# Moving VectorE's four sums for the hidden operands within each channel step

### What is the reference?

```python
def _moe2_ref(x, w_tok1, w_tok2, w_ch1, w_ch2) -> np.ndarray:
    xt = x.transpose(0, 2, 1)
    h = np.maximum(xt @ w_tok1, 0.0) @ w_tok2
    u = x + h.transpose(0, 2, 1)                     # 4 x 576 x 512
    h2 = np.maximum(u @ w_ch1, 0.0) @ w_ch2          # 512 -> 1536 -> 512
    return (u + h2).astype(np.float32)
```

### Which lines change?

In the steps 1 to 8 (`late`), the sums 3 and 4 of the step before, which stood ahead of the reads of up product 4 and 5, now stand behind the reads of product 5 (`take_c22`) and ahead of that of product 6 (`take_c12`). The sums 1 and 2 of the step itself, which stood behind `take_c12`, now stand behind the last output half (`out_half(j, 5, d)`) and ahead of `out_whole(j, 6)`. In the step 0 and in the last pass the order is as it was. What each sum computes and waits for is unchanged.

```diff
             for i in range(STEPS + 1):
                 j = i - 1
+                late = 0 < i < STEPS
...
-                if i:
+                if i and not late:
                     combine_h(j, 3)
                     combine_h(j, 4)
                 if i < STEPS:
                     take_c21(i)
                     for p in range(FP):
                         take_c22(i, p)
+                    if late:
+                        combine_h(j, 3)
+                        combine_h(j, 4)
                     take_c12(i)
                     if i == 0:
                         add_x(B - 1, 2 * KD - 2)
                         add_x(B - 1, 2 * KD - 1)
-                    combine_h(i, 1)
-                    combine_h(i, 2)
+                    if not late:
+                        combine_h(i, 1)
+                        combine_h(i, 2)
...
                         out_half(j, 5, d)
                         if i == STEPS - 1:
                             rest_h(i, d)
+                    if late:
+                        combine_h(i, 1)
+                        combine_h(i, 2)
                 if 0 < i < STEPS:
                     out_whole(j, 6)
```

### What does the profiler show before the change?

The page is one execution under the profiler, slowest core; times in us unless marked ns, Lnnn a source line. Parts: engine busy times, 40 slices in busy tenths (PEclk is TensorE's granted clock), DMA queues, the critical chain, the costliest instruction groups (busy, mean ns, idle before and its releaser), DMA issues.

```text
span 954.6 us, 17794 instructions
## 1 busy us (share of the span) xinstructions
PE 923.7 (97%) x6192; PEld 879.0 (92%) x6192; DVE 778.2 (82%) x1268; ACT 550.6 (58%) x1264; POOL 527.2 (55%) x566
## 2 busy tenths in 40 slices
PE   4999999999999999999999999999989999999996
PEld 3888989989989889999999999989989999999996
DVE  6899999998999979899999998544777777777785
ACT  5899999999999965444445444134332223322343
POOL 6787887887888251677777763039870222202230
PEclk9999999999999999999999999999999999999998
DMA  4233323332222100445555544506559684598303
GB/s 111 67 82 88 81 75 101 95 86 66 52 59 62 31 26 11 142 143 151 153 152 148 151 128 150 213 34 264 217 212 382 240 297 165 207 319 298 112 23 133
DMA packets 143706, 131.87 MB, mean 138 GB/s; under 512 B 67184, under 2 KB 123536, under 8 KB 143632
## 3 DMA queue, kind: packets, MB, share of 16 engines
q1 hardware_dynamic: 142736, 130.46, 42.1%
q10 hardware_dynamic: 896, 0.48, 0.2%
HBM read 87.56 MB, written 43.34 MB: 137 GB/s over the span
## 4 chain that ended last, share of the span: by engine, by line
PE 92%; DVE 2%; POOL 2%; issue 1%; ACT 1%; DMA 1%; SPq 0%; DVEq 0%; POOLq 0%; ACTq 0%
PE psum L995 20%; PE psum L997 19%; PE psum L996 19%; PE psum L963 9%; PE psum L945 8%; PE psum L983 7%; PE psum L977 5%; PE psum L934 1%; PE psum L922 1%; PE psum L1082 1%; POOL times_cos L737 0%; POOL times_sin L738 0%; DVE r L1805 0%; DMA out_dram<-staged 0%; PE psum L1218 0%
## 5 line engine op out<-in xcount | busy, mean ns | idle before, releaser
L1571 DVE TENSOR_REDUCE neg_max<-psum 128x1 f32<-128x576 f32 (+1 forms) x160 | 119.8, 749 | 4.8 <-PE psum L945 3.3
L1282 ACT ACTIVATE probs<-psum,neg_max 128x576 f32<-128x576 f32 (+1 forms) x160 | 118.5, 740 | 5.5 <-DVE neg_max L1571 3.8
L963 PE MATMUL psum<-ident,probs 128*128 128x128 f32 x800 | 113.9, 273 | 2.0 <-ACT pT_whole L1295 2.0
L945 PE MATMUL psum<-kT_hi,qT 128*128 128x288 f32 x320 | 101.1, 331 | 3.6 <-ACT probs L1282 2.0
L963 PEld LDWEIGHTS psum<-ident,probs 128*128 128x128 f32 x800 | 95.4, 140 | 9.3 <-DVE pT_lo L1588 5.0
L887 POOL TENSOR_TENSOR xT<-xT,down_copy 128x768 f32<-128x768 f32 x18 | 34.2, 1910 | 125.0 <-DVE xT L1857 124.9
L995 PE MATMUL psum<-h_op,w_slot 128*128 128x384 f32 x252 | 87.2, 346 | 6.8 <-DVE xT L1833 5.6
L945 PE MATMUL psum<-kT_lo,qT 128*128 128x288 f32 x320 | 90.7, 298 | 0.0
L995 PE MATMUL psum<-u_op,w_slot 128*128 128x384 f32 x252 | 85.3, 339 | 2.0 <-DVE c L1780 1.3
L997 PE MATMUL psum<-h_op,w_slot 128*128 128x384 f32 x252 | 85.8, 340 | 0.0
L996 PE MATMUL psum<-h_op,w_slot 128*128 128x384 f32 x252 | 85.7, 340 | 0.0
(11 more groups left out here) (169 smaller groups left out, 2935.6 us busy)
## 6 DMA issues: line engine op xcount, KB each, us to landing
u_op<-u_kept SPq DMA_DIRECT2D x42, 768.0 KB, 6.2
u_kept<-u_op SPq DMA_DIRECT2D x21, 768.0 KB, 3.2
w_slot<-up_w_kept SPq DMA_DIRECT2D x21, 512.0 KB, 7.1
w_slot<-down_w_kept SPq DMA_DIRECT2D x21, 512.0 KB, 4.9
raw_piece<-in_moe_w_ch_dram SPq DMA_DIRECT2D x96, 64.0 KB, 2.3
up_w_kept<-piece_hi SPq DMA_DIRECT2D x12, 448.0 KB, 2.8
up_w_kept<-piece_lo SPq DMA_DIRECT2D x12, 448.0 KB, 3.7
down_w_kept<-piece_hi SPq DMA_DIRECT2D x12, 448.0 KB, 2.8
```

What stands on the lines that cost most here:

```text
L945: ins = t.matmul(bank[:, x, 0:HALF], qT[i][:, tile * P:(tile + 1) * P], keys[:, x * HALF:(x + 1) * HALF], start=(n == 0), stop=(n == 1))
L963: ins = t.transpose(bank[:, at:at + P], probs[i][:, tile, at_key:at_key + P], ident[:, :])
L1282: a.activation(probs[i][0:m, tile, :].rearrange("p (x n) -> p x n", x=2), score_banks[(NT * kk + tile) % 2][0:m, :, 0:HALF], ACT.Exp, bias ...
L1571: d_.tensor_reduce(neg_max[0:m, at:at + 1], score_banks[at][0:m, :, 0:HALF], AX.XY, ALU.max, negate=True).then_inc(maxed, 1)
```

### What were the times without the change?

| | |
|---|---|
| time before, median of 3 runs | 956.33 us (954.64 to 957.77) |
| the profiled execution's own time | 956.44 us |
| its span | 954.6 us |
| TensorE busy (share of the span) | 923.7 us (97%) |
| VectorE busy | 778.2 us (82%) |
| ScalarE busy | 550.6 us (58%) |
| GpSimd busy | 527.2 us (55%) |
| mean granted TensorE clock, share of full speed | 0.994 |
| share of TensorE in the chain that ended last | 92% |
| steady channel steps, 740 to 860 us: TensorE, VectorE, GpSimd busy | 120.0, 90.9, 23.3 us |
| last stretch, 900 to 955 us: TensorE, VectorE, GpSimd busy | 45.9, 37.3, 9.2 us |

### What was predicted before the run?

The prediction took TensorE to bound the channel steps, so moved sums could win little. Its terms, 3.5 - 1.3 + 3, were summed as plus 5 us, giving 961.3 us, range 957.5 to 966.

### Faster or slower?

Change in run time: +0.43%.

| | before | after |
|---|---|---|
| median | 957.27 us (9 runs, 954.64 to 959.32) | 960.84 us (9 runs, 958.56 to 961.80) |
| ratio, 95% interval | | 1.0043 (1.0032 to 1.0053) |
| span of the profiled execution | 954.6 us | 959.0 us |
| TensorE, VectorE, GpSimd busy | 923.7, 778.2, 527.2 us | 927.7, 782.1, 532.9 us |
| mean granted TensorE clock | 0.994 | 0.991 |

0.0043 of 957 us is 4.1 us. The two medians of the table differ by 3.6 us, the two profiled spans by 4.4 us.

The account below looks back on a forecast made before the run.

Parts of the forecast that it names:

- Net 0.5 us per step, seven times, 3.5 us in all: Channel steps: late reads stall TensorE 0.6 to 1.0 us per step, the old 0.26 us wait vanishes; plus 3.5 us.
- Minus 1.3 us in step 1: Step 1: sums 3 and 4 no longer delay a read TensorE awaits 1.3 us; at most minus 1.3 us.
- Plus 3 us in the last step: Final chain: sums 1 and 2 move in ahead of 3 and 4; plus 1.9 us clear, near 3 with contention.
- The way to a faster kernel: VectorE precedes GpSimd, no step stalls, step 1 regains 3 us, end costs nothing: 953 us; faster by over 0.3%: 0.06.

### Why was the prediction right?

The forecast was 961.3 us, 5 us above the time before it; measured were 960.84 us and a loss of 0.43%, 4.1 us. The mechanism was the one named: VectorE's first two sums (1 and 2) in their new place meet GpSimd's additions, and TensorE waits for reads that come late. That the total came so near is in part chance, as the terms below show.

**The main cause.** The loss comes from the new place of sums 1 and 2: moved alone they cost 0.41% (ratio 1.0041, 1.0022 to 1.0060), about what the whole change costs. Of that, 2.19 us lie in the six steady channel steps (29.6 us each before) and 1.72 us in the last stretch, from the first copy of the last step's up products to the end. These sums read two SBUF tiles each, and in their new place, right behind the last output half, GpSimd is adding from SBUF too. The two take turns. Sum 2 took 2.42 us there against 0.96 us in its old place; VectorE's read of down product 6 and two low parts (what rounding leaves of an operand) moved back behind it, and the half of up product 2 was read only from 780.33 to 780.9 us in a step where TensorE's next matmul, which needs it, was due at 780.23. TensorE stood idle for 0.62 us there. Sum 2 before, then sum 2, GpSimd's two additions and TensorE's wait after:

```profile
790.13 0.96 DVE L1807 SCALAR_TENSOR_TENSOR h_t<-c,c 128x768 f32<-128x768 f32 x1
...
773.74 2.42 DVE L1807 SCALAR_TENSOR_TENSOR h_t<-c,c 128x768 f32<-128x768 f32 x1
...
771.11 4.22 POOL L887 TENSOR_TENSOR xT<-xT,down_copy 128x768 f32<-128x768 f32 x2 [21.84 <-DVE xT L1857]
...
781.02 0.41 PE L995 MATMUL psum<-u_op,w_slot 128*128 128x384 f32 x1 [0.62 <-DVE c L1770]
```

Such waits came in four of six steady steps, and the six became 2.19 us longer (2.15 us with sums 1 and 2 alone moved). With GpSimd's second addition cut to 8 of each 192 columns, and VectorE's order as it is after the change, sum 2 took 0.96 us, all six steps came back to 29.6 us and the time was 957.10 us (ratio to the kernel before 1.0014 instead of 1.0043). The Trainium skill, SBUF — State Buffer, section "Who interferes with whom", says that a VectorE instruction with two SBUF inputs contends with a GpSimd instruction that reads SBUF; the trace agrees, with 2.42 against 0.96 us.

**Net 0.5 us per step, seven times, 3.5 us in all: the mechanism was right, the count was not.** The four long steps lost 0.5 to 0.6 us each, as forecast (a new idle time of 0.5 to 0.6, and the old wait of 0.26 ahead of up product 4 gone). Two slips in this term cancelled. Counted from the step's first up copy, the half of up product 2 was read 0.94 us later than before, where the forecast's figures (about 2 us, less 0.85 us of free time) make 1.15; and TensorE needed it 0.3 us after its old end, not 0.5. But two of the six lost nothing. In those GpSimd's pair of additions took 3.81 us instead of 4.2, and the low part behind it 2.30 instead of 2.45 to 2.60, and VectorE came just in time. The same two steps had the shorter pairs before the change too, 3.17 and 3.16 us against 3.50 in the others; the forecast priced all seven by one step. Why these additions are shorter stays open. The seventh, in the last step, kept its length too: from its first up copy to the copy of its first down product it took 17.39 us against 17.28 before, with eight transposes of finished output (0.87 us) between up products 2 and 3, which give VectorE the time. So 2.2 us, not 3.5.

**Minus 1.3 us in step 1, from sums 3 and 4 no longer holding up the reads of products 4 and 5: that step failed.** The wait of 1.3 us did go. But the chain of step 1 hangs on GpSimd's preparation of the next block's operands and on ScalarE behind it, not on TensorE: TensorE came earlier to the output half of down product 2 and waited 3.5 us for it instead of 2.6, and this wait ended only 0.6 us earlier in the step (24.3 us after the step's first up copy, against 24.9). The chain of the kernel after there (start us, us, what):

```profile
695.84 2.30 POOL u_t L864
...
699.00 0.84 ACT h_op L1481
...
701.74 0.94 DVE xT L1857
702.69 0.47 DVE xT L1833
703.29 0.66 PE psum L995
```

Behind that wait TensorE's granted clock was 0.50 (1.2 GHz) from 704 to 708 us and 0.58 in the next; before, it was 0.50 to 0.52 from 704 to 707 and 0.77 in the next. So more matmuls came at the slow spacing, 0.32 us apart instead of 0.17, and the 0.6 us were lost again: the step took 36.46 us against 36.14. The 0.32 us between them is no sure cost of the change, for two other kernels with the same order in step 1 took 36.32 us (GpSimd's addition cut short) and 36.03 us (sums 1 and 2 of the last step put back). With sums 3 and 4 alone moved, the wait was 4.2 us, the step 37.06 us and the time 957.18 against 956.23 us, ratio 1.0006 (0.9986 to 1.0025). In none of the four is the 1.3 us won; the term comes to about nothing.

**Plus 3 us in the last step, where sums 1 and 2 now stand in the final chain ahead of sums 3 and 4: right in kind, too large.** The stretch became 1.72 us longer, and with those two sums of the last step alone put back it was 1.32 us shorter again. Over all profiled kernels it took 63.43 to 63.88 us in the three with the two sums in the new place there, and 61.78 to 62.46 us in the three with them in the old one. VectorE's timeline of the kernel after, in that stretch:

```profile
927.50 2.59 DVE L1807 SCALAR_TENSOR_TENSOR c<-c,r 128x768 f32<-128x768 f32 x1
930.19 0.96 DVE L1807 SCALAR_TENSOR_TENSOR h_t<-c,c 128x768 f32<-128x768 f32 x1
931.07 0.95 DVE L1857 TENSOR_TENSOR y<-psum,xT 128x768 f32<-128x768 f32 x1
932.40 2.34 DVE L1817 TENSOR_TENSOR h_op<-h_t,h_op 128x768 fp32r<-128x768 f32 x1 [0.38 <-ACT h_op L1481]
934.66 2.43 DVE L1805 TENSOR_TENSOR r<-r,h_t 128x768 f32<-128x768 f32 x1
937.02 0.95 DVE L1807 SCALAR_TENSOR_TENSOR c<-c,h_t 128x768 f32<-128x768 f32 x1
...
941.36 0.55 DVE L1833 TENSOR_TENSOR xT<-psum,xT 128x384 f32<-128x384 f32 x1
```

Counted from the last step's first up copy (892.82 us before, 895.50 after), the low part at L1817 ended at 34.5 us before and at 39.2 after, 4.8 us later. Sum 4 (the last L1807) then took 0.95 us instead of the 2.45 before, since GpSimd's additions were done by then (at 936.3 us): 1.5 us came back. The output half at L1833 started at 42.8 before and 45.9 after, 3.1 us later. That is the 3 us of the forecast, in part by chance: neither the 4.8 nor the 1.5 us that came back was in its sum. What it left out besides is TensorE's clock behind that half. TensorE's timeline of before, at the end of its wait for it:

```profile
936.26 0.66 PE L995 MATMUL psum<-h_op,w_slot 128*128 128x384 f32 x1 [2.98 <-DVE xT L1833]
936.72 0.52 PE L996 MATMUL psum<-h_op,w_slot 128*128 128x384 f32 x1
937.04 0.52 PE L997 MATMUL psum<-h_op,w_slot 128*128 128x384 f32 x1
...
939.94 1.03 PE L1218 MATMUL psum<-ident,y 128*128 128x128 f32 x8
```

And of after, at the same place (this view's window ends inside the eight transposes, so it counts six):

```profile
942.05 0.41 PE L995 MATMUL psum<-h_op,w_slot 128*128 128x384 f32 x1 [1.39 <-DVE xT L1833]
942.30 0.34 PE L996 MATMUL psum<-h_op,w_slot 128*128 128x384 f32 x1
942.48 0.34 PE L997 MATMUL psum<-h_op,w_slot 128*128 128x384 f32 x1
...
944.45 0.82 PE L1218 MATMUL psum<-ident,y 128*128 128x128 f32 x6
```

Before, the matmuls behind the wait came 0.32 us apart, and it took 3.7 us to the transposes (939.94 - 936.26); after, they came 0.17 us apart and it took 2.4 (944.45 - 942.05). That is 1.3 us back. In the kernel after the late sums had split the wait in two: 2.7 us for ScalarE's copies of the first down product, which stand behind a rounding that needs sum 2, and 1.4 us for the half. The half clock followed the first of these, as TensorE's stretches of after show (us, busy us (instructions), granted clock, DMA share, GB/s):

```profile
930.00:933.00 3.00, 0.30 (x3) 1.00 0.01 3
933.00:935.00 2.00, 2.00 (x10) 0.78 0.04 8
935.00:937.00 2.00, 2.00 (x10) 0.50 0.00 0
937.00:939.00 2.00, 2.00 (x13) 0.87 0.00 0
939.00:942.00 3.00, 1.66 (x13) 1.00 0.55 211
942.00:944.00 2.00, 1.95 (x10) 1.00 0.54 208
```

The slow matmuls at 933 to 938 us cost nothing there: VectorE worked without idle time from 932.40 us to the half, and TensorE waited 1.39 us for it afterwards anyway.

**The way to a faster kernel,** VectorE ahead of GpSimd each time, did not come: in every steady step sum 2 took 2.1 to 2.4 us, the last stretch grew, and step 1 did not regain 3 us.

Added up: 2.19 in the steady steps, 1.72 at the end and 0.32 in step 1 are 4.2 us, against 3.5 + 3 - 1.3 in the forecast. The two losses were taken too large, by 1.3 us each, and the gain of 1.3 us did not come, so the errors partly cancelled and the sum is nearer than its terms.

### What carries over to other kernels?

Idle time on an engine is only room if the engine beside it is not using what the moved work needs: ahead of the read of product 6 there were 1.5 us idle, and two sums of 0.96 us fitted when GpSimd's addition was short, but took 3.5 us beside it. Before moving work into a gap, lay the two engines' timelines side by side there and price the work at the contended duration that the trace already shows. Taking a wait off an engine (1.3 us in step 1) is worth nothing if what it meets next is set by another chain.

### What did the runs show of the hardware?

VectorE and GpSimd took turns instruction by instruction, also where GpSimd had two additions one behind the other. With VectorE's sums beside them a pair of additions took 4.22 us instead of 3.50, and sum 1 was done in 1.07 us, between the two; the second sum (2.42 us against 0.96) waited for the second addition and ended 0.83 us behind it. With the second addition cut short, the second sum took 0.96 us. VectorE's read out of PSUM with one SBUF tile ran beside an addition without loss: 0.56 us for 384 columns at 771.14 us in the kernel before, while GpSimd added from 770.16 to 773.66.

The place of a wait decided what its clock loss cost. The half clock (granted 0.50, 1.2 GHz) behind a wait of 3.0 us stretched the final chain by 1.3 us before the change: 3.7 us from the wait to the transposes, against 2.4 at full clock. After it, the half clock fell in a stretch that VectorE bounded, and cost nothing: TensorE still waited 1.39 us afterwards.
